# Fp32r transposes, probabilities two deep and a later product with V in an attention, gated FFN and FFN kernel

### Which function is being tuned?

```python
B, H, S, D = 4, 8, 576, 64                      # q, k, v: (B, H, S, D)
k_p = k.reshape(B, H, 72, 8, D).mean(axis=3)    # pooled by 8; v_p likewise
attn = softmax(q @ k_p.T / sqrt(D))             # 576 x 72 for each head
x = (attn @ v_p) as 2304 tokens x 512
xn = x / sqrt(mean(x * x) + 1e-6) * rms_g
x = (silu(xn @ w_gate) * (xn @ w_val)) @ w_out  # 512 -> 1536 -> 512
y = silu(x @ w_in) @ w2_out                     # 512 -> 2048 -> 512
```

### Which lines change?

Five things are changed. Every transpose but the warming ones reads its block and the identity as fp32r words; a copy of the identity is made for it by ScalarE. The transposed probabilities have two buffers, and pv stands one step later (tile s - 2 in step s), as do the transposed tokens (s - 5); the last steps make up for it. ScalarE waits before its copy for the pv of two tiles back. On TensorE 15 more transposes that nobody reads are issued, 5 after the first keys and 10 after the second queries. GpSimd's mean of squares of a tile is moved behind the other work of its step.

```diff
--- before.py
+++ after.py
@@ -55,20 +55,23 @@
         return found
 
     order = [("q", 0)]
-    for s in range(NT + 2):
+    for s in range(NT + 1):
         if s == 0:
             order.append(("keys", 0))
         if s < NT:
             order.append(("scores", s))
-        if 0 <= s - 1 < NT:
+        if s >= 1:
             order.append(("prT", s - 1))
         if s + 1 < NT:
             order.append(("q", s + 1))
-        if 0 <= s - 4 < NT - 3:
-            order.append(("x", s - 4))
+        if 0 <= s - 5 < NT - 5:
+            order.append(("x", s - 5))
         order += [("keys", b) for b in range(1, B) if first_tile[b] - 1 == s]
-        if 0 <= s - 1 < NT:
-            order.append(("pv", s - 1))
+        if 0 <= s - 2 < NT - 2:
+            order.append(("pv", s - 2))
+        if s >= NT - 1:
+
+            order += [("x", s - 4), ("pv", s - 1)]
         order.append(("step", s))
 
     order = order[:order.index(("pv", NT - 1)) + 1] + [("x", NT - 3), ("unit", 0), ("x", NT - 1)]
@@ -383,6 +386,7 @@
         assert spot <= ring_at[2] + SLOT
         spot = c_at + RAW
         ident = at(spot, "ident", [P, P])
+        ident_r = at(spot + 4 * P + 448, "ident_r", [P, P], F32R)
         vmask = at(spot + 4 * P, "vmask", [P, RC, HS])
         vmask8 = at(spot + 4 * P + 64, "vmask8", [P, RC, HS])
         idle = at(spot + 4 * P + 128, "idle", [P, 1])
@@ -397,13 +401,19 @@
         assert RC * HS <= 16
 
         pr = at(ah_at, "pr", [P, 2, RC * P])
-        prT = at(ah_at + 8 * RC * P, "prT", [P, RC, P])
+        prT = [at(a, f"prT{i}", [P, RC, P]) for i, a in enumerate((ah_at + 8 * RC * P, o_at[0]))]
         xs = [at(a, f"xs{i}", [P, DM]) for i, a in
               enumerate((ah_at + 12 * RC * P, ah_at + 12 * RC * P + 4 * DM, v_at + 8 * DM))]
         assert 3 * RC * P + 2 * DM <= 2 * TILES // 4
         kvp = at(q_at, "kvp", [P, 2, RC, D])
         ktwice = at(q_at + 8 * RC * D, "ktwice", [P, RC, 2, D])
         qs = at(v_at, "qs", [P, 2, H, D])
+
+        qs_words = at(v_at, "qs_words", [P, 2, H, D], F32R)
+        ktwice_words = at(q_at + 8 * RC * D, "ktwice_words", [P, RC, 2, D], F32R)
+        pr_words = at(ah_at, "pr_words", [P, 2, RC * P], F32R)
+        xs_words = [at(a, f"xs_words{i}", [P, DM], F32R) for i, a in
+                    enumerate((ah_at + 12 * RC * P, ah_at + 12 * RC * P + 4 * DM, v_at + 8 * DM))]
         sq = at(x_at[1] + 4 * 4 * RC * POOL * D, "sq", [P, DM])
         qT = at(c_at, "qT", [P, KC, P])
 
@@ -483,6 +493,7 @@
         o_ps = ps[:, 6:8, 0:HB * E].rearrange("p b (h e) -> p b h e", e=E)
 
         s_const, s_mask, s_ident = sem("const_made"), sem("mask_made"), sem("ident_made")
+        s_identr = sem("rounded_ident_made")
         s_pad0, s_pad, s_clear = sem("k0_pad_cleared"), sem("pad_cleared"), sem("kT_pr_cleared")
         s_q = [sem(f"q_loaded{i}") for i in range(2)]
         s_k = [sem(f"k_loaded{i}") for i in range(2)]
@@ -1023,7 +1034,6 @@
                 pool_rest(1, kind)
                 mean_square(kind)
             for n in range(2, NT):
-                mean_square(n)
 
                 for b in (2, 3):
                     for kind in (0, 1):
@@ -1051,6 +1061,7 @@
                     ring_low(made_at["r", 1], (0,))
                 if n == 16:
                     ring_low(made_at["r", 1], (1,))
+                mean_square(n)
 
             ring_low(made_at["r", 1], (2,))
             for i in range(2, MADE):
@@ -1401,6 +1412,8 @@
                         flat[half, 0:R].rearrange("p (c e j) -> p c e j", e=2, j=SP)[:, :, e, :], ACT.Copy)
                 last.then_inc(s_kTc, 1)
 
+            act.wait_ge(s_ident, 1)
+            act.activation(ident_r[:, :], ident[:, :], ACT.Copy).then_inc(s_identr, 1)
             for i, lo in ((1, 0), (2, KPARTS[2][0])):
                 hi = KPARTS[i][1]
                 act.wait_ge(s_kpartsum, i + 1)
@@ -1420,9 +1433,9 @@
                         exp(n - 1)
                 elif what == "prT":
                     act.wait_ge(s_pTm, n + 1)
-                    if n >= 1:
-                        act.wait_ge(s_o, n)
-                    act.activation(prT[:, :, :], prT_ps, ACT.Copy).then_inc(s_pTc, 1)
+                    if n >= 2:
+                        act.wait_ge(s_o, n - 1)
+                    act.activation(prT[n % 2][:, :, :], prT_ps, ACT.Copy).then_inc(s_pTc, 1)
                     if n == NT - 2:
                         exp(NT - 1)
                     if n == NT - 1:
@@ -1882,6 +1895,14 @@
 
         @block.tensor
         def _(pe):
+            def turned(block_t, block):
+                return pe.transpose(block_t.bitcast(F32R), block, ident_r[:, :])
+
+            def warm(count):
+
+                for _ in range(count):
+                    pe.transpose(ps[:, 7, 0:P], ident[:, :], ident[:, :])
+
             def transpose_k(b):
                 if b >= 1:
                     pe.wait_ge(s_kTc, b)
@@ -1892,17 +1913,17 @@
                         pe.wait_ge(s_ktwice, 1 if c < KPARTS[2][0] else 2)
                     else:
                         pe.wait_ge(s_ksum, b + 1)
-                    last = pe.transpose(flat[:, c * P:(c + 1) * P],
-                                        ktwice[:, c, :, :].rearrange("p e d -> p (e d)"), ident[:, :])
+                    last = turned(flat[:, c * P:(c + 1) * P], ktwice_words[:, c, :, :].rearrange("p e d -> p (e d)"))
                 last.then_inc(s_kTm, 1)
 
             def transpose_q(n):
                 pe.wait_ge(s_q[n % 2], 16 * sum(len(parts(i)) for i in range(n % 2, n + 1, 2)))
                 if n >= 1:
                     pe.wait_ge(s_qTc, n)
+                else:
+                    pe.wait_ge(s_identr, 1)
                 for c in range(KC):
-                    last = pe.transpose(q_ps[:, c, :], qs[:, n % 2, 2 * c:2 * c + 2, :].rearrange("p h d -> p (h d)"),
-                                        ident[:, :])
+                    last = turned(q_ps[:, c, :], qs_words[:, n % 2, 2 * c:2 * c + 2, :].rearrange("p h d -> p (h d)"))
                 last.then_inc(s_qTm, 1)
 
             def scores(n):
@@ -1926,7 +1947,7 @@
                     pe.wait_ge(s_pTc, n)
                 pe.wait_ge(s_kTc, sum(1 for b in range(B) if first_tile[b] <= n + 1))
                 for c in range(RC):
-                    last = pe.transpose(prT_ps[:, c, :], pr[:, n % 2, c * P:(c + 1) * P], ident[:, :])
+                    last = turned(prT_ps[:, c, :], pr_words[:, n % 2, c * P:(c + 1) * P])
                 last.then_inc(s_pTm, 1)
 
             def attend(n):
@@ -1948,7 +1969,7 @@
                             last = pe.matmul(
                                 o_ps[r0:r0 + m, bank, lo - bank * HB:hi - bank * HB, :]
                                 .rearrange("p h e -> p (h e)"),
-                                prT[:, c, r0:r0 + m],
+                                prT[n % 2][:, c, r0:r0 + m],
                                 vb[b % 2][:, c, lo - H0[c]:hi - H0[c], :].rearrange("p h e -> p (h e)"),
                                 start=(i == 0), stop=(i == len(jobs) - 1), skip_group_check=True)
                 last.then_inc(s_o, 1)
@@ -1958,7 +1979,7 @@
                 if n >= 1:
                     pe.wait_ge(s_xc, n)
                 for c in range(KC):
-                    last = pe.transpose(x_ps[:, c, :], xs[n % 3][:, c * P:(c + 1) * P], ident[:, :])
+                    last = turned(x_ps[:, c, :], xs_words[n % 3][:, c * P:(c + 1) * P])
                 last.then_inc(s_xT, 1)
 
             def weights_of_unit(u):
@@ -2166,13 +2187,16 @@
 
 
             pe.wait_ge(s_ident, 1)
-            for _ in range(WARM):
-                pe.transpose(ps[:, 7, 0:P], ident[:, :], ident[:, :])
+            warm(WARM)
             for what, n in order:
                 if what == "q":
                     transpose_q(n)
+                    if n == 1:
+                        warm(10)
                 elif what == "keys":
                     transpose_k(n)
+                    if n == 0:
+                        warm(5)
                 elif what == "scores":
                     scores(n)
                 elif what == "prT":
```

### What did one profiled run look like?

How to read it: one execution, slowest core, us unless ns; L and a number is a source line. 1 busy time by engine, 2 the same in 40 slices (tenths; PEclk the granted TensorE clock), 3 DMA queues, 4 the chain that set the end, 5 groups by cost and what they waited for, 6 DMA issues and landing times.

```text
span 855.9 us, 14078 instructions
## 1 busy us (share of the span) xinstructions
PE 847.4 (99%) x5292; PEld 831.0 (97%) x5292; DVE 553.8 (65%) x835; ACT 360.1 (42%) x640; POOL 421.6 (49%) x415
## 2 busy tenths in 40 slices
PE   7999999999999999999999999999999999999998
PEld 7999999999999999999899899999999999999998
DVE  6789757876546579965654345569634798335873
ACT  4689745543221325555553222225333534134521
POOL 6898999883428480577673044280261700004300
PEclk9999999999999999999999999999999999999999
DMA  9971578778969987565779489997689748687762
GB/s 266 280 203 40 222 265 320 269 309 303 353 215 406 412 330 273 188 265 221 280 299 370 156 301 366 373 402 254 258 310 352 247 188 289 249 333 248 256 238 108
DMA packets 95203, 235.79 MB, mean 275 GB/s; under 512 B 23072, under 2 KB 69920, under 8 KB 83616
## 3 DMA queue, kind: packets, MB, share of 16 engines
q1 hardware_dynamic: 95136, 234.90, 75.7%
HBM read 164.10 MB, written 70.78 MB: 274 GB/s over the span
## 4 chain that ended last, share of the span: by engine, by line
PE 98%; DMA 1%; DVE 0%; ACT 0%; SPq 0%; issue 0%
PE ps L2028 17%; PE ps L2027 17%; PE ps L2026 17%; PE ps L2164 5%; PE ps L2163 5%; PE ps L2162 5%; PE ps L1948 4%; PE ps L2124 3%; PE ps L2123 3%; PE ps L2122 3%; PE ps L2093 3%; PE ps L2094 3%; PE ps L2092 3%; PE ps L1917 2%; PE ps L2068 2%; PE ps L2067 2%
## 5 line engine op out<-in xcount | busy, mean ns | idle before, releaser
L2026 PE MATMUL ps<-xh,wr 128*128 128x384 f32 x840 | 281.2, 335 | 0.0
L2028 PE MATMUL ps<-xh,wr 128*128 128x384 f32 x840 | 280.8, 334 | 0.0
L2027 PE MATMUL ps<-xl,wr 128*128 128x384 f32 x840 | 280.7, 334 | 0.0
L2027 PEld LDWEIGHTS ps<-xl,wr 128*128 128x128 f32 x840 | 157.7, 188 | 0.3
L2026 PEld LDWEIGHTS ps<-xh,wr 128*128 128x128 f32 x840 | 157.7, 188 | 0.3
L2028 PEld LDWEIGHTS ps<-xh,wr 128*128 128x128 f32 x840 | 157.6, 188 | 0.0
L2163 PE MATMUL ps<-ew,efh 128*128 128x256 f32 x336 | 95.1, 283 | 0.0
L2164 PE MATMUL ps<-ew,efl 128*128 128x256 f32 x336 | 95.1, 283 | 0.0
L2162 PE MATMUL ps<-ew,efh 128*128 128x256 f32 x336 | 95.1, 283 | 0.0
L1606 DVE TENSOR_TENSOR qt<-ps,qt 128x384 f32<-128x384 f32 x84 | 46.3, 556 | 49.4 <-PE ps L2028 49.4
L964 POOL TENSOR_TENSOR eh<-eh 128x768 f32<-128x768 f32 x8 | 17.2, 2170 | 122.8 <-DVE efl L1683 122.8
(11 more groups left out here) (198 smaller groups left out, 1770.3 us busy)
## 6 DMA issues: line engine op xcount, KB each, us to landing
wr<-ring_home SPq DMA_DIRECT2D x40, 1792.0 KB, 9.8
ring_home<-wr SPq DMA_DIRECT2D x20, 1792.0 KB, 8.0
ew<-ending_home SPq DMA_DIRECT2D x8, 2048.0 KB, 8.8
out_home<-wo SPq DMA_DIRECT2D x14, 1024.0 KB, 9.4
fw<-fold_home SPq DMA_DIRECT2D x8, 1536.0 KB, 7.5
ew<-out_home SPq DMA_DIRECT2D x24, 512.0 KB, 6.9
fw<-out_home SPq DMA_DIRECT2D x18, 512.0 KB, 6.5
ending_home<-eb SPq DMA_DIRECT2D x16, 512.0 KB, 10.7
```

The source lines that it names most:

```text
L2026: pe.matmul(out_ps, w_hi, x_hi, start=first and c == 0, stop=False, skip_group_check=True)
L2027: pe.matmul(out_ps, w_hi, x_lo, start=False, stop=False, skip_group_check=True)
L2028: ins = pe.matmul(out_ps, w_lo, x_hi, start=False, stop=c == 1, skip_group_check=True)
```

### What were the times without the change?

| what | us |
|---|---|
| time, median of 3 runs | 857.6 (857.34 to 858.31) |
| span of the profiled execution | 855.9 |
| TensorE (PE) busy | 847.4 (99%) |
| VectorE (DVE) busy | 553.8 (65%) |
| GpSimd (POOL) busy | 421.6 (49%) |
| ScalarE (ACT) busy | 360.1 (42%) |

### Did it help?

Slower: a run takes 0.62% more time than it did.

The changed kernel takes 863.23 us (median of 4 runs, 861.92 to 865.25) against 857.47 us before; the ratio is 1.0062, with a 95% interval of 1.0045 to 1.0079. It is slower, by 0.6%, which is clear of the interval. The span of its profiled execution is 860.6 us, 4.7 us more than before.

A forecast was written before the change was run, and what follows sets the result against it. It took TensorE as nearly full in the attention from 20 us, with VectorE limiting steps from 50 to 90 us and the FFN passing the gain on; 1 + 2.5 + 1.5 - 0.2 = 4.8 us gave 852.8 us, range 848.5 to 857.5.

The forecast's parts named there:

- four terms: Whole kernel: 1 us from 50 to 90 us, 2.5 in the first eight steps, 1.5 from the later pv, less 0.2.
- The later product: First attention steps: pv a step later takes ScalarE's copy of 0.71 us off the chain, counted as 1.5 us gained.
- The rate of the transposes: Attention: 254 transposes at some 80 ns in place of 110, 7.6 us of TensorE work in all, 0.4 us a step.
- the 2.5 us counted for the first eight steps: First eight attention steps: VectorE has room but GpSimd is busy 9.52 of 10 us; 0.35 us a step gained.
- the 1 us for the rest: Attention from 50 to 90 us: VectorE nearly full, a step shrinks by little over 0.1 us, about 1 us in ten.
- The unread transposes: Attention on TensorE: the 15 added transposes fall into waits and cost about 0.2 us.
- The strongest way to the other side: Attention: short fp32r transposes run at the scores' 129 ns, 19 ns more on each of 254, about 862 us; slower, chance 0.11.
- The other rival: VectorE or GpSimd sets every step, or GpSimd's first weights come late for an earlier FFN; near 857 us; same, chance 0.17.

### Why was the prediction wrong?

The prediction was 852.8 us, a gain of 4.8 us from four terms; the kernel became slower by 5.8 us in the medians. The main cause of the measured outcome is the order in which the product with V, and the transposes of the tokens with it, stand a step later: with the order of before and the old place of GpSimd's mean of squares put back, and all else of the change kept, the kernel took 858.91 us, 1.0008 of before, against 1.0062 with the change. Putting back the mean of squares alone took 865.70 us, so it is the order.

**The later product was counted as 1.5 us gained; it is the term with the wrong sign, and the step that failed.** The prediction took ScalarE's copy of 0.71 us off the chain and did not price what a deeper pipeline costs at its ends. The trace of before has only 0.9 us of waits of the product for that copy in all:

```profile
15.64 1.74 PE L1948 MATMUL ps<-vb,prT 128*128 128x130 f32 x12 [0.58 <-ACT prT L1425]
...
19.75 1.77 PE L1948 MATMUL ps<-vb,prT 128*128 128x130 f32 x12 [0.36 <-ACT prT L1425]
```

And the time was not to be had there: the scores of tile 2 begin at 17.55 us with the product in front of them moved away, after waiting 2.59 us for VectorE's subtraction of the maximum, and at 17.56 us with the product back in place. The cost came in two places.

- *The beginning, about 2 us.* GpSimd takes the mean of squares of tile 0 and only then pools the values of the second batch. The tile's product came later, and ScalarE squared the result at 26.88 us in place of 20.65. So GpSimd stood 3.49 us idle and pooled those values 3.8 us later, and VectorE, which needs them before its next softmax, held up the scores of tile 6 by 2.14 us. With GpSimd pooling those values first, and the late product kept, that wait was 0.17 us and the kernel took 860.88 us, 1.0037 of before (1.0024 to 1.0051), against 1.0062 (1.0045 to 1.0079) with the change. The intervals overlap a little, but the spans say the same, 858.4 against 860.6 us.
- *The end, about 1.7 to 2 us.* One product more stands behind the last scores, and there it is not hidden: from the last scores to the last product it takes 10.7 us, against 7.7 with the order of before. The steps in front give back about 1.2 to 1.4 us of the 3.0, since one product fewer stands before the last scores. Two kernels without the cost at the beginning (GpSimd's values first, and the product late only from step 8 on) have spans of 858.4 and 858.7 us, against 856.7 with the order of before.

A late product that was caught up in a step of its own, late or early in the attention, saved nothing (864.37 and 863.38 us): the step with two products lasted 10.0 and 6.8 us, where a usual one lasts about 4, because the second product waits for VectorE's division and the transposes between the two for ScalarE's norm.

**The clock was not in the sum, and a part of the loss goes with it.** The mean granted clock was 0.994 to 0.996 in the four executions of the changed kernel and 1.000 in all ten with the order of before. By estimate, 0.004 of 860.6 us is 3.4 us of full clock not granted; how much of that reaches the end is not shown. In the changed kernel's profile the clock was 0.55 and 0.59 from 18 to 20 and from 20 to 22 us, behind the wait of 2.59 us, and 0.50 and 0.65 from 66 to 68 and from 68 to 70 us, after TensorE had been busy 3.63 of the 5 us from 60 to 65. The step of tile 12 lasted 7.27 us there, against 4.77 at 1.00 with the product late only from step 8 on. The clock is not the main part. The later order with plain fp32 transposes took 862.23 us in an execution with a clock of 1.000. At the same clock of 0.996 the kernel with GpSimd's values first took 860.88 and 861.44 us and the changed kernel 861.92 to 864.12. And the kernel late only from step 8 on had a clock of 1.000 in its profile and still a span 2.0 us longer than with the order of before: that is the drain, less what the steps in front of it give back.

**The rate of the transposes was right, and it was worth nothing.** The estimate of 80 ns for an fp32r transpose, from a line through two widths of matmul, was met: 5 in 0.40 us. But of the 2.5 us counted for the first eight steps (0.35 us a step would be 2.8) and the 1 us for the rest, none arrived. With the fp32r transposes alone the kernel took 1.0009 of before (1.0000 to 1.0019), and the changed kernel with plain fp32 transposes took 1.0061, as against 1.0062. With the order of before the faster steps brought TensorE 1.0 us ahead by tile 11; one wait of 1.25 us for VectorE took that back at tile 12, and the last scores were 0.3 us early. The last product was then 0.8 us late (92.24 against 91.46 us): in the drain one sum of VectorE began 0.02 us behind an instruction of GpSimd and took 2.08 us, where in the kernel before it began 0.01 us ahead and took 0.95. The failing step is that TensorE's full windows were read as the limit of a step until 50 us and VectorE's only as a limit on the rest, where some gain was still counted. An engine that is busy 10 of 10 us beside one at 9.76 is not alone, and a lead won earlier ends where the other engine is full. This is the window of before in which the lead was lost (VectorE's is the third busy time):

```profile
50.00:60.00 10.00, 10.00 (x82) 9.52 (x81) 9.76 (x16) 8.28 (x18) 9.59 (x10) 1.00 0.61 171
```

**The unread transposes** were counted as a small cost of 0.2 us, and nothing contradicts that. With the order of before, all ten executions with them had a mean clock of 1.000; with the fp32r transposes alone, without them, six of ten had, and the profile of one of the others shows 0.61 from 10 to 20 us. That they hold the clock up is likely but not shown, since the second buffer also differs, and in the later order they did not. Both kernels have the same time within their intervals.

**The place of GpSimd's mean of squares** was not priced at all. Put back to the beginning of its step, with the later product kept, it made the kernel 865.70 us, 1.0086 of before (1.0071 to 1.0101), so by the medians its move helps the later product by about 2 us; the intervals overlap, and it was not moved alone with the order of before.

**The strongest way to the other side** was named as slow short fp32r transposes, at about 862 us. The time is near by luck, the mechanism is not the one that acted: they ran at 80 ns. The other rival, that VectorE or GpSimd sets every step and the time stays near 857, comes nearest to what the fp32r transposes showed by themselves.

### What carries over to other kernels?

A stage moved one step later in a software pipeline must be charged at both ends: at the start every engine that takes something from it begins later, even one with work that does not depend on it if its program order puts the wait first, and at the end one more stage stands uncovered. Before counting a gain from a faster instruction, look for the engine that is nearly as full as the one that gets faster, in the same windows and in the later ones. If an order must change, look at what each of the other engines issues next, and move independent work in front of the wait that will now be longer.

### What did the runs show of the hardware?

A transpose of a 128x128 block took 110 ns on fp32 words (five in 0.55 us) and 72 to 80 ns on fp32r words (four in 0.29 us to five in 0.40 us), back to back at a granted clock of 1.00.

VectorE's sums of 128x768 words lasted 0.95 us or up to 2.08 us, by what GpSimd did at their start. With the order of before put back, this is VectorE's timeline:

```profile
84.04 2.08 DVE L1571 TENSOR_TENSOR xl<-xt,xh 128x768 fp32r<-128x768 f32 x1
...
89.12 0.95 DVE L1571 TENSOR_TENSOR xl<-xacc,xh 128x768 fp32r<-128x768 f32 x1
```

And GpSimd's in the same kernel:

```profile
84.02 1.28 POOL L913 TENSOR_TENSOR wr<-wt,wr 128x512 fp32r<-128x512 f32 x1
...
88.46 0.73 POOL L895 TENSOR_TENSOR wt<-wt,raw_b 128x256 f32<-128x256 f32 x1
89.27 1.39 POOL L897 TENSOR_TENSOR wt<-raw_b,wt 128x256 f32<-128x256 f32 x1
```

Where GpSimd began first, at 84.02, VectorE's instruction took 2.08 us, 1.1 us more than at 89.12, where it began first; there GpSimd's instruction, begun at 89.27, took 1.39 us in place of 0.73. The kernel before has the first of these pairs the other way round, VectorE ahead by 0.01 us:

```profile
84.12 0.95 DVE L1561 TENSOR_TENSOR xl<-xt,xh 128x768 fp32r<-128x768 f32 x1
84.13 2.08 POOL L905 TENSOR_TENSOR wr<-wt,wr 128x512 fp32r<-128x512 f32 x1
```

The engine that began first kept its own time, and the other took nearly the sum of both, 0.95 and 1.28 us. The two look to run one after the other. A lead of 0.01 us is the last digit of these rows; that one of the two was long each time, and which, is plain from them. In three profiles in which VectorE came second here, by 0.01 or 0.02 us (the order of before put back, the fp32r transposes alone, and the late product caught up early in the attention), the last scores and the last product lay 7.7 us apart; in the two in which it came first and the order at the end was that of before (the kernel before, and the late product caught up at tile 14), 6.6 us. The wait of 1.25 us at tile 12 came behind a sum of 2.07 us, begun while GpSimd was at work.

The Trainium skill, in "Perfetto Trace Analysis", section "Optimizing Scalar/DVE Operations", says that GpSimd and VectorE share an SBUF read port, which some VectorE instructions hold alone. These rows agree with that for sums of this kind. They mean that two engines that each look 95% full can be full of each other's waits, and that which of them begins first, by hundredths of a us, can decide 1.1 us.
